# A second layer's input pair in another place of SBUF

**Profile.** One profiled execution on the slowest core, in us unless ns is written; L12 is line 12 of the kernel. 1 busy time (PEld: TensorE's weight loads), 2 busy tenths in 40 slices (PEclk: granted clock), 3 DMA queues, 4 the chain that ended last, 5 costly groups with the idle time before them and its releaser, 6 DMA issues.

```text
span 793.1 us, 11547 instructions
## 1 busy us (share of the span) xinstructions
PE 745.3 (94%) x4410; PEld 656.1 (83%) x4410; DVE 477.2 (60%) x823; ACT 310.1 (39%) x648; POOL 184.1 (23%) x187
## 2 busy tenths in 40 slices
PE   2556999999999999999999999999999999999997
PEld 2545999999998888888888888888888888888886
DVE  6345888878978786888688754934242432434222
ACT  4354455455356444644554245431211212121211
POOL 4277533334524332434233200000000000000000
PEclk9757999999999999999999999999999999999999
DMA  7961232223223221231110053030110202000000
GB/s 203 259 215 61 78 102 72 101 75 105 69 81 105 88 79 58 87 105 61 42 54 1 1 182 120 1 110 4 36 39 0 74 1 74 0 34 1 34 0 34
DMA packets 40057, 56.37 MB, mean 71 GB/s; under 512 B 3457, under 2 KB 29058, under 8 KB 39618
## 3 DMA queue, kind: packets, MB, share of 16 engines
q1 hardware_dynamic: 39570, 54.57, 22.3%
q10 hardware_dynamic: 432, 1.06, 0.4%
HBM read 47.65 MB, written 7.96 MB: 70 GB/s over the span
## 4 chain that ended last, share of the span: by engine, by line
PE 83%; DVE 7%; POOL 3%; DMA 2%; SPq 2%; issue 1%; ACT 1%; ACTq 0%; DVEq 0%; POOLq 0%
PE bank L663 25%; PE bank L627 20%; PE bank L641 5%; PE bank L643 5%; PE bank L642 5%; PE bank L553 4%; PE bank L677 3%; PE bank L679 3%; PE bank L678 3%; PE bank L645 3%; PE bank L646 2%; PE bank L561 1%; PE bank L568 1%; POOL wproj L369 1%; PE bank L590 1%
## 5 line engine op out<-in xcount | busy, mean ns | idle before, releaser
L627 PE MATMUL bank<-x_split,w_hi 128*128 128x512 f32 (+2 forms) x560 | 170.7, 372 | 2.2 <-ACT x_split L759 2.2
L627 PE MATMUL bank<-x_split,w_lo 128*128 128x512 f32 (+2 forms) x336 | 121.9, 365 | 0.0
L627 PEld LDWEIGHTS bank<-x_split,w_hi 128*128 128x128 f32 x560 | 103.9, 191 | 16.2 <-ACT x_split L759 2.6
L795 ACT ACTIVATE g_full<-bank 128x512 f32<-128x512 f32 (+2 forms) x112 | 59.8, 534 | 143.7 <-PE bank L627 142.0
L993 DVE SCALAR_TENSOR_TENSOR g_full<-g_full,beta,bank 128x512 f32<-128x512 f32 (+2 forms) x112 | 74.7, 667 | 38.4 <-ACT g_full L795 37.5
L641 PE MATMUL bank<-g_hi,wproj 128*128 128x512 f32 (+2 forms) x224 | 84.9, 379 | 3.5 <-DVE g_lo L974 3.5
L1014 DVE TENSOR_TENSOR best<-bank,first_of_max 128x512 f32<-128x512 f32 x36 | 24.9, 692 | 103.9 <-PE bank L663 77.4
L804 ACT ACTIVATE g_hi<-g_full 128x512 fp32r<-128x512 f32 (+2 forms) x112 | 63.2, 564 | 61.4 <-DVE g_full L993 61.3
L974 DVE TENSOR_TENSOR g_lo<-g_full,g_hi 128x512 fp32r<-128x512 f32 (+2 forms) x112 | 70.3, 627 | 18.9 <-ACT g_hi L804 18.1
L643 PE MATMUL bank<-g_hi,wproj 128*128 128x512 f32 (+2 forms) x224 | 81.5, 364 | 0.0
L642 PE MATMUL bank<-g_lo,wproj 128*128 128x512 f32 (+2 forms) x224 | 81.4, 363 | 0.0
(11 more groups left out here) (115 smaller groups left out, 1399.6 us busy)
## 6 DMA issues: line engine op xcount, KB each, us to landing
u_bcast<-u_scratch SPq DMA_DIRECT2D x24, 512.0 KB, 4.4
kv<-in_kv SPq DMA_DIRECT2D x24, 324.0 KB, 3.0
out<-final SPq DMA_DIRECT2D x6, 640.0 KB, 3.8
q_t<-in_q_t SPq DMA_DIRECT2D x24, 120.0 KB
k_t<-in_k_t SPq DMA_DIRECT2D x48, 60.0 KB
wproj_raw<-in_w_out SPq DMA_DIRECT2D x4, 640.0 KB, 10.5
o_gate<-in_o_gate SPq DMA_DIRECT2D x4, 640.0 KB, 4.8
w_raw<-in_w_max SPq DMA_DIRECT2D x2, 1152.0 KB, 6.5
```

What stands on the lines that cost most here:

```text
L627: ins = pe.matmul(ps[:, 0:cols], w[:, a, f], xs[:, x, 0:cols], start=(m == 0), stop=(m == 7))
L795: act.activation(gf[:, n % GF_SLOTS, 0:cols], hid[j % HID_BANKS][:, 0:cols], ACT.Relu, scale=-1.0).then_inc(neg_done, 1)
```

**Starting point.**

| what | value |
|---|---|
| time, median of 3 runs | 793.49 us (793.34 to 794.3) |
| profiled execution, its own time | 794.83 us |
| its span in the profile | 793.1 us |
| PE busy | 745.3 us, 94% |
| DVE busy | 477.2 us, 60% |
| ACT busy | 310.1 us, 39% |
| PE clock, last 34 of 40 slices | 9 tenths or more |
| chain that ended last: PE | 83% |
| L663, matmuls that read `x_split_b` and `w_hi` | x270, mean 394 ns |
| L663, matmuls that read `x_split_a` and `w_hi` | x270, mean 390 ns |

**Reference program.**

```python
# layer 1
h = x @ w_in                                   # 320 -> 2048
g = np.maximum(h, 0.0) + alpha * np.minimum(h, 0.0)
x = g @ w_out                                  # 2048 -> 320
# layer 2
h = np.maximum(np.maximum(x @ w1, x @ w2), x @ w3)   # 320 -> 768, three times
out = h @ w_out                                # 768 -> 320
```

**Modification.** The second pair (`x2_in_b`, `x2_split_b`) is placed from the start of `g_full` on, over `g_full`, `g_hi` and the larger part of `g_lo` (6144 bytes of each partition for the loaded tile, 10240 for the split one), and not from the start of `w1_hi` on. The queue that issues its first load waits for all `g_lo` to be made and for all projections of layer 1, and not for all hidden tiles.

```diff
-        cursor[0] = w1h_at
+        cursor[0] = gf_at
         xin_b, _ = sb("x2_in_b", [128, 3, T2], F32)
         x2_b, _ = sb("x2_split_b", [128, 5, T2], F32R)
-        assert cursor[0] <= wp_at
+        assert cursor[0] <= att_at
...
             store_rows(NBLK - 2)
             store_rows(NBLK - 1)
 
-            sp.wait_ge(hid_out, J1 * NBLK)
+            sp.wait_ge(g_lo_done, J1 * NBLK)
+            sp.wait_ge(proj_out, J1 * NBLK)
             load_x2(1, 1)
```

**Effect.** Change in run time: -0.38%.

| what | before | after |
|---|---|---|
| time, median of 7 runs each | 793.92 us (793.32 to 794.3) | 790.75 us (790.44 to 791.93) |
| ratio, 95% interval | | 0.9962 (0.9951 to 0.9973) |
| profiled execution: own time, span | 794.83, 793.1 us | 790.44, 788.7 us |
| PE busy | 745.3 us | 742.5 us |

The kernel became faster by 0.4% in this comparison. All comparisons are of fast executions: one of the eleven of the changed kernel in the second comparison took 1907.3 us and is left out of its ratio.

A forecast was written before the change was run, and what follows sets the result against it. TensorE was taken as the bound before and after. The waits counted 0; a fast new place would give 793.5 - 2.1 = 791.4 us, but an unchanged rate was held somewhat likelier: forecast 793.3 us, range 791.0 to 794.6.

The forecast's parts named there:

- a forecast of no change: Whole kernel: 793.3 us forecast, with a chance of 0.55 for a time within 0.2% of the kernel before.
- The two new waits cost and bring nothing: Load of the second pair: both waits already met when the queue reaches them, some 12 us of slack; term 0.
- The old place of the second pair costs 0.039 us for each hidden tile, 2.1 us in all: Layer 2, three blocks of 18 tiles reading the second pair: output distance 44.04 us against 43.42 for the first pair.
- An unchanged rate is somewhat likelier than the gain, because layer 1 streams from the same bytes at the slow rate: Layer 2's second pair at its new place: layer 1 streams there at 0.233 us per matmul; within 0.2% given 0.55.
- The prediction's caveat: Layer 1's slow streaming from the new place does not settle layer 2's rate, since layer 1's weights lay elsewhere.
- The range began at 791.0 us: Whole kernel: low end of the forecast range 791.0 to 794.6 us; faster by over 0.2% given 0.34.
- Slower, if the new address collides with the weight loads: Layer 2, new place near its weights: 2.1 us more, 795.6 us; slower by over 0.2% given 0.11.

The follow-up runs named there:

- the second comparison: The changed kernel measured once more against the kernel before on the same chip: 791.49 us against 792.76, ratio 0.9982 (0.9973 to 0.9991).

**Why the time fell, and why a forecast of no change was wrong.**

The main cause: in three of layer 2's six blocks TensorE streamed x from a tile whose distance from the weights was 128 bytes over a multiple of 256, and eight matmuls of 512 columns took 1.86 us in place of 1.81. TensorE is the bound there, so 54 hidden tiles, each of eight matmuls, at 0.039 us make 2.1 us. The new place happens to stand at a multiple of 256 bytes from the weights. Layer 2 took 262.44 us before and 260.42 after, from the copy of layer 1's last rows to the last copy of the output. With the second pair left in its old region and moved by just 128 bytes, the time fell from 793.53 us, the kernel before measured beside it, to 791.23, and layer 2 took 260.42 us too; with the pair in its new region but 384 bytes higher, layer 2 took 262.40 us and the kernel 792.91.

Point by point:

- *The two new waits cost and bring nothing.* Right. The second pair's load was issued 0.59 us behind the same store of rows as before (0.58 there), and with the waits alone the kernel took 793.38 us against 793.53. One reading was off without harm: 524.50 us is the start of the last matmul of the last projection, which began at 522.86.
- *The old place of the second pair costs 0.039 us for each hidden tile, 2.1 us in all.* Right to 0.1 us: layer 2's stretch fell by 2.02 us, 262.44 to 260.42.
- *An unchanged rate is somewhat likelier than the gain, because layer 1 streams from the same bytes at the slow rate.* This step failed, and with it the forecast of 793.3 us. It weighed the rate as a property of the streamed address. The runs showed a property of two addresses. Layer 1 streams `g_hi` at 128 bytes over a multiple of 256 from its weights, and needs 3.73 us for 16 matmuls; layer 2 streams x from the same bytes at a multiple of 256 from its own weights, and needs 1.81 us for 8. The same 16 matmuls of layer 1 took 3.62 us once two small vectors had been taken out from between its weights and its other tiles, so that these lie at equal remainders. The prediction's caveat, that layer 1's weights lay elsewhere, was the point itself. The distances between the tiles could be added up from the sizes in the code, and their remainders sort the first pair as fast and the second pair and both parts of layer 1 as slow.
- *The range began at 791.0 us.* Too narrow. The gain alone, 793.5 - 2.1, put the time at 791.4, and only 0.4 us were left below it for scatter. The medians of the change were 3.2 us below in one comparison and 1.3 in another, so that the 790.75 us of the first owe about 1.1 us to chance as far as is known. A likely source is the first 50 us of the program, which wait for loads from HBM: in the profiles before and after they differ by 2.4 us with nothing changed there.
- *Slower, if the new address collides with the weight loads.* It did not happen. Even in the new region and 128 bytes over a multiple of 256 from the weights, layer 2 took 262.40 us, what the old place costs, and no more.

What stays open is the mechanism below this. TensorE's weight loads last 188 ns on the mean in both cases, and no run tells what in the engine takes the extra time. The Trainium skill, page "SBUF — State Buffer", section "Who interferes with whom", gives TensorE two independent read ports, one for the streamed operand and one for weights, and says that TensorE never waits on anyone. Two reads that never touch each other do not fit what was measured here: 1.86 against 1.81 us for eight matmuls, by the relative address of the two reads alone. The measurement decides.

**What to carry to other kernels.**

Where TensorE is the bound and each matmul loads new weights, add up the start addresses of the streamed tiles and of the weights, and keep them at equal remainders by 256 bytes. In this kernel two small vectors of 64 bytes each lay between the first layer's weights and the tiles behind them; with them moved to the end, and nothing else changed, it took 786.29 us in place of 793.53. A tile that is moved for another reason brings a new remainder with it, so read the distance between matmuls for both old and new place before the move is called neutral. When two stretches with the same instruction differ in rate, compare all operands' addresses, not that of one.

**What the runs showed of the hardware.**

- A stream of weight load and 512-column fp32r matmul, at full granted clock (2.4 GHz; 1.00 in the stretches of both pairs), has a distance of 0.226 to 0.227 us from start to start when both tiles' addresses agree in their remainder by 256 (1.81 us for 8, 3.63 for 16), and 0.233 when they are 128 apart (1.86 for 8, 3.73 for 16). At 64 bytes apart a tile of eight matmuls costs 0.015 us more than at 0 (43.62 us for a block of layer 2), at 128 apart 0.039 more (44.04), at 256 apart nothing (43.38, where equal remainders gave 43.40).
- It is the relative address: with layer 2's weights moved by 128 bytes, the second pair, at its old bytes, went from the slow rate to the fast one, and the first pair, moved along with the weights, stayed fast (43.32 us for every block of layer 2).
